# Value loads and value pooling moved two steps earlier in the attention stage of an attention, mixture-of-experts and FFN kernel

### What is the reference?

```python
# attention: B, H, S, D = 8, 8, 576, 64, keys and values averaged over 8 positions
k_p = k.reshape(B, H, S // 8, 8, D).mean(axis=3)
v_p = v.reshape(B, H, S // 8, 8, D).mean(axis=3)
attn = softmax(q @ k_p.T / sqrt(D));  x = attn @ v_p          # x: 4608 x 512
# top-2 of 8 experts, 512 -> 1024 -> 512
noisy = x @ w_gate + log1p(exp(x @ w_noise)) * noise
top2 = argpartition(-noisy, 2)[:, :2];  top2_w = softmax of the two
x = sum over the two of top2_w * (relu(x @ w1[e]) @ w2[e])
# FFN, 512 -> 2048 -> 512
h = x @ w_in;  out = (h - tanh(h)) @ w_out
```

### What does the change do?

The load of the values' second part for batch 1 is issued before the first expert weights. In the loop of the sync queue, both value loads are two batches ahead of the step and stand earlier in the order, the second of them ahead of the key load. VectorE pools the next batch's first part of keys and of values both at step 4; before it was keys at step 3 and values at step 6.

```diff
@@ sync queue, start
             load_k(1, 0)
             load_v(1, 0)
+            load_v(1, 1)
             for c in range(2):
                 load_w(c, w_src(0, c))
@@ sync queue, body(b, ahead)
                     load_k(b + 1, 1)
                 if not is_first(b):
                     store_x(b - 1, 2)
+                if ahead:
+                    load_v(b + 2, 0)
                 if not is_last(b):
-                    load_v(b + 1, 1)
                     load_q(b + 1, 1)
                 if not (isinstance(b, int) and b < 2):
                     store_route(b - 2)
@@
                 if not is_last(b):
                     load_q(b + 1, 2)
                 if ahead:
+                    load_v(b + 2, 1)
                     load_k(b + 2, 0)
-                    load_v(b + 2, 0)
                 store_x(b, 0)
@@ VectorE, body(b)
-                    if s == 3 and not last:
+                    if s == 4 and not last:
                         pool_keys(b + 1, 0)
-                    if s == 6 and not last:
                         pool_values(b + 1, 0)
```

### What did one profiled run look like?

One profiled execution on the slowest core, in us unless ns is written; L12 is line 12 of the kernel. 1 busy time (PEld: TensorE's weight loads), 2 busy tenths in 40 slices (PEclk: granted clock), 3 DMA queues, 4 the chain that ended last, 5 costly groups with the idle time before them and its releaser, 6 DMA issues.

```text
span 2040.6 us, 36207 instructions
## 1 busy us (share of the span) xinstructions
PE 1913.8 (94%) x13072; PEld 1746.3 (86%) x13073; DVE 1004.9 (49%) x1982; ACT 821.4 (40%) x1720; POOL 531.9 (26%) x535
## 2 busy tenths in 40 slices
PE   5888845999999999999999979999999999999999
PEld 5887834989899999999998968999988999999898
DVE  4775754232321313131323227667777666777765
ACT  4775732232322313232323224444454444445444
POOL 2335342212122112211121222232232223223222
PEclk9987866999999999999999998999999999999999
DMA  8765415222231313131222221110000011000000
GB/s 202 177 157 122 112 29 176 76 86 90 74 106 52 128 41 124 53 130 43 89 86 77 103 88 52 41 52 31 31 31 31 31 40 52 31 31 31 31 31 21
DMA packets 88741, 152.35 MB, mean 75 GB/s; under 512 B 13216, under 2 KB 56352, under 8 KB 85888
## 3 DMA queue, kind: packets, MB, share of 16 engines
q1 hardware_dynamic: 62656, 98.98, 15.1%
q0 software_dynamic: 26048, 52.89, 9.6%
HBM read 111.51 MB, written 40.33 MB: 74 GB/s over the span
## 4 chain that ended last, share of the span: by engine, by line
PE 87%; DVE 4%; issue 3%; another core or an unknown queue 2%; DMA 1%; ACT 1%; POOL 1%; DVEq 0%; POOLq 0%; ACTq 0%; SPq 0%
PE banks L739 13%; PE banks L738 13%; PE banks L737 13%; PE banks L728 13%; PE banks L729 13%; PE banks L730 13%; PE banks L718 3%; PE banks L603 2%; PE banks L624 2%; PE banks L612 1%; PE banks L643 1%; DMA k_raw<-in_k 1%; PE banks L590 1%; POOL slot_row L487 0%
## 5 line engine op out<-in xcount | busy, mean ns | idle before, releaser
L728 PE MATMUL banks<-x_hi,w_hi 128*128 128x256 f32 x2304 | 639.2, 277 | 5.2 <-DVE x_lo L1256 4.1
L729 PE MATMUL banks<-x_lo,w_hi 128*128 128x256 f32 x2304 | 638.5, 277 | 0.0
L730 PE MATMUL banks<-x_hi,w_lo 128*128 128x256 f32 x2304 | 638.5, 277 | 0.0
L737 PE MATMUL banks<-w_hi,h_hi 128*128 128x512 f32 x1184 | 467.2, 395 | 3.0 <-DVE h_lo L1280 3.0
L739 PE MATMUL banks<-w_hi,h_lo 128*128 128x512 f32 x1184 | 465.9, 394 | 0.0
L738 PE MATMUL banks<-w_lo,h_hi 128*128 128x512 f32 x1184 | 463.1, 391 | 0.0
L728 PEld LDWEIGHTS banks<-x_hi,w_hi 128*128 128x128 f32 x2304 | 434.9, 189 | 8.2 <-DVE x_lo L1256 4.9
L729 PEld LDWEIGHTS banks<-x_lo,w_hi 128*128 128x128 f32 x2304 | 435.0, 189 | 2.5
L730 PEld LDWEIGHTS banks<-x_hi,w_lo 128*128 128x128 f32 x2304 | 434.8, 189 | 0.0
L566 POOL TENSOR_SCALAR large<-u_sq 128x512 uint8<-128x512 f32 x144 | 222.4, 1545 | 585.2 <-ACT u_sq L990 317.7
L1263 DVE SCALAR_TENSOR_TENSOR h_lo<-banks,h_hi 128x512 fp32r<-128x512 f32 x144 | 99.6, 692 | 379.6 <-ACT h_hi L941 227.4
(11 more groups left out here) (142 smaller groups left out, 2109.8 us busy)
## 6 DMA issues: line engine op xcount, KB each, us to landing
w_raw<-in_moe_w SPq DMA_DIRECT2D x32, 1024.0 KB
y<-y_rows SPq DMA_DIRECT2D x18, 1024.0 KB, 5.0
q_sb<-in_q SPq DMA_DIRECT2D x32, 288.0 KB, 5.7
x_rows<-x_sb SPq DMA_DIRECT2D x32, 288.0 KB, 3.7
out_x<-y_sb SPq DMA_DIRECT2D x36, 256.0 KB, 2.1
k_raw<-in_k SPq DMA_DIRECT2D x16, 288.0 KB, 4.1
v_raw<-in_v SPq DMA_DIRECT2D x16, 288.0 KB, 4.8
k_raw<-in_k POOLq DMA_DIRECT2D x16, 288.0 KB, 4.9
```

The source lines that it names most:

```text
L728: pe.matmul(part, hi, x_hi[:, c, :], start=(c == 0), stop=False)
L729: pe.matmul(part, hi, x_lo[:, c, :], start=False, stop=False)
L730: mm = pe.matmul(part, lo, x_hi[:, c, :], start=False, stop=(c == NC - 1))
L737: pe.matmul(p_y[m][:, :], hi, w_hi[par][:, o:o + DM], start=(j == 0), stop=False)
```

### How fast was the old version?

| | |
|---|---|
| time, median of 3 | 2045.48 us (2042.17 to 2048.32) |
| the profiled execution | 2042.17 us, span 2040.6 us |
| busy over the span | TensorE 94%, VectorE 49%, ScalarE 40%, GpSimd 26% |
| 40 to 80 us (batches 0 to 2) | TensorE busy 39.20 us, clock 1.00, DMA share 0.97, 219 GB/s |
| 110 to 145 us (a batch of the loop) | TensorE busy 30.16 us, clock 0.80, DMA share 0.60, 129 GB/s |
| 180 to 215 us (a batch of the loop) | TensorE busy 29.87 us, clock 0.80, DMA share 0.58, 126 GB/s |
| from one step's row maximum (L1061) to the next, batch 1 | 54.97 to 57.71 us: 2.74 us |

### What did the forecast say?

No single engine was taken to bound the attention stage (TensorE busy 29 to 30 of about 35 us per batch). Loop 5, batch 1 3 and start 4 sum to 12 us slower: 2057 us, range 2042 to 2074.

### Did it help?

New time over old: 1.0065, so slower.

The changed kernel took 2057.12 us (median of 5 runs, 2055.09 to 2060.89) against 2045.38 us of the kernel before in the same session: slower by 11.7 us. The ratio on record is 1.0065 (95% interval 1.0047 to 1.0084); it is taken over all runs, and the quotient of the two medians is 1.0057.

The account below looks back on a forecast made before the run.

Parts of the forecast that it names:

- the start: Kernel start: the weight loads go out later and the next keys queue behind them, so those keys come 4 us late.
- batch 1: Second batch of the attention stage: no VectorE idle time to hide the later key load, keys about 3 us late.
- the loop: Later attention batches: VectorE's 3.35 us idle hides later keys; bunched transfers cost 1 us a batch, 5 in all.
- Nothing to gain from earlier values: Attention stage: loading values two steps earlier gains next to nothing, since VectorE never waited for values there.
- The chain of a key load: Attention loop: key load out at 182.6, lands in 3.7 us, GpSimd 1 us, adding DMA 4.8 us: ready at 192 us.
- The way to the other side: Attention steps 4 and 5: earlier loads thin out clashing adds, five batches gain 2 us each: 2035 us; 0.13 faster.

### Why was the prediction right, and which of its terms were off?

The prediction said 2057 us, slower by 12 us, and 2057.12 us was measured. The main cause of the loss is the order in the sync queue: the load of the next batch's keys stands behind a value load that can't start before step 1 of the following batch, while those keys are pooled at step 4. With these two loads exchanged and all else kept, the changed kernel took 2049.3 us, 1.0013 of the kernel before instead of 1.0065.

The prediction named this mechanism and its direction. That the sum came out to the tenth is luck: of its three terms, 4 us for the start, 3 for batch 1 and 5 for the loop, the second was too small by half and the other two too large, and the kernel before alone moved by 2.5 us between two sessions (2045.38 and 2047.85 us).

- **Nothing to gain from earlier values: right.** VectorE never waited for values before the change. And in the changed kernel the earlier load had no chance to help: GpSimd takes its adds in order, and in batch 1 the values loaded at 43.3 us got their add at 65.0, right behind that of the late keys. With the pooling moved alone the kernel stayed where it was within the noise (2048.56 against 2047.85 us, ratio 1.0005, interval 0.9996 to 1.0015).
- **The chain of a key load (load, 3.7 us; GpSimd, 1 us; adding DMA, 4.8 us): right in form, too short.** In batch 1 the key load went out at 59.8 us, GpSimd issued the add at 64.3, and the keys were pooled at 71.4. That is 4.5 us to the add instead of 3.7, and 7.1 from there instead of 5.8 (1 and 4.8). Six more transfers and the values' add ran beside it. The Trainium skill, page "DMA: Bandwidth & Descriptors", section "SWDGE vs HWDGE vs iDMA", says that adding while copying is for DMAs issued by GpSimd alone, so one part needs two transfers in a row with GpSimd between them. In this trace every add stands on GpSimd and waits for the sync queue's load.
- **Batch 1, predicted 3 us, measured 6.7.** The size was off: 5.2 us of waiting for keys and 1.2 for the values behind them. The prediction counted neither the chain's 2 us more nor the values, whose add stands behind that of the keys. With the two loads exchanged batch 1 took 24.6 us, as before the change (24.7).
- **The start, predicted 4 us, is the term that failed.** The prediction had the two 1 MB weight loads and the keys behind them start later, and the keys be 4 us late at their use. They did start later (the weights at 34.98 instead of 28.47 us), and the keys were there at 54.6 us, where 54 had been worked out. But VectorE waited for them only 0.34 us, since it came to them not at 50.5 but at 54.25. Batch 0 became 3.7 us longer, so the number looks right, but by something the prediction did not have: TensorE ran its matmuls at about half the rate (12 of them in 2.18 us against 1.22) until 39 us or later, instead of until 34 us. With the pooling moved alone 2.7 of the 3.7 us are there, and with both loads put back (keys ahead of the waiting values, weights ahead of the early values) batch 0 still took 30.5 us against 28.2; the medians of these two kernels are within 1 us of the kernel before. What sets the moment at which TensorE turns quick stays open. The late weights and keys fell into that time and added only about 1.3 us: with the weights put first again as well as the key load, the kernel took 2048.04 instead of 2049.3 us, and this is within the noise. With the weights put first alone, it took 2063.96 us, no gain at all; what made that kernel no better than the changed one stays open.
- **The loop, predicted to lose nothing but 1 us a batch for crowding: right for its reason, and the 5 us did not show.** The five batches together take 175.5 us after the change, and 175.4 with both loads put back. VectorE waits 3.5 to 4.6 us for keys in batches 2 to 5 (1.5 in batch 6), yet four of the five batches are within 0.7 us of before. What hides this is the time that GpSimd's scatters cost, twelve small writes of row numbers a batch. Without them in either kernel, the batches of the loop take 25.3 to 25.6 us before the change and 31 to 33 after it, and the kernels are 37.7 us apart instead of 10 to 12.
- **The way to the other side (the waits of 3 to 5 us in steps 4 and 5 come from adds that clash, earlier loads thin them out, 2035 us): wrong.** Those waits went when the scatters were taken out of the kernel before, with the adds all still there and a batch of the loop at 25.6 us.

### What carries over to other kernels?

In a queue whose instructions run in order, a load may stand only behind waits that end before its own use, less the whole chain to it; ask of every load that is moved ahead what now stands behind it. Here the transfer that was moved was not the one that became late. And when a long wait costs little, look for the time that covers it: once that is removed, the hidden cost comes out (the kernels were then 37.7 us apart instead of 12), so the order has to be mended first. Last, when a stretch has the predicted length, look whether it has it for the predicted reason: batch 0 was 3.7 us longer where 4 was predicted, and the keys behind that 4 were waited for 0.34 us.

### What did the runs show of the hardware that was not expected?

GpSimd's small scatters held up engines that don't depend on them. Without the twelve a batch (each about 0.9 us of issue, 96 rows of 4 bytes) a batch of the loop took 25.6 us instead of 31 to 36, and the kernel 1980.43 instead of 2047.35 us; some of this is the tail, where the last twelve scatters stand on the chain and take 13 us. In the changed kernel with both loads put back, ScalarE stood 5.4 to 6.4 us twice in most batches of the loop, for 4.5 us and more of it with its inputs ready in the batch looked at, and went on within 1.6 us of the end of GpSimd's sixth scatter. The Trainium skill, page "SBUF — State Buffer", section "SBUF: two separate sides", says that TensorE and ScalarE never wait on anyone for their SBUF ports, so by that page a port of SBUF is not the reason. Nor does loading of code show as the reason: the DMA queues that carry instructions moved nothing between 142 and 200 us, where ScalarE stood three times. The runs here show the coupling, not what makes it, and nothing was tried to tell issue from landing.

TensorE's granted clock went with it. By batch, it was 0.80 to 0.84 of full speed in the loop of the kernel before. Without the scatters, where TensorE had no such stand, it was 1.00, its level of 2.4 GHz, in every batch. In the changed kernel without scatters, where the wait for keys leaves TensorE idle, it was 0.84 or 0.89 in the loop.

At the start of the kernel the granted clock's column misses something. It reads 1.00 through batch 0 in all kernels, but 12 matmuls of one line took 2.18 us at 36.2 us in the changed kernel and 1.17 us at 44.5 us, not far from the ratio of TensorE's two levels (1.2 and 2.4 GHz). TensorE had been idle for 2.5 us before 30.8 us, in the kernel before as well. The lengths of the matmuls themselves are the surer sign there.
